# Attention scores in quarter-array products instead of half-array ones, and turned keys without padding

## What was changed

The 128 weight columns of `score_later` are taken in two parts of 64, each with a matmul of its own into 64 partitions of the bank. A product then has 48 rows and 64 columns of weights and covers one quarter of the array, and there are 16 products a tile where there were 8; the moving operand stays 128 columns. The turned keys are stored and loaded as 2 x 48 columns per pair of heads instead of 2 x 64, of which 16 were zeros: two of the four storing DMAs write 16 columns in place of 32. `add_up` then has 48 weight columns in place of 64.

```diff
-    turned_keys = nc.dram_tensor("turned_keys", (TILE, PAIRS, P), F32).ap()
+    turned_keys = nc.dram_tensor("turned_keys", (TILE, PAIRS, 2 * HD), F32).ap()
...
-        k_tok = sb("k_tok", [P, PAIRS, P])
+        k_tok = sb("k_tok", [P, PAIRS, ROWS])
...   keys_by_token, for later tiles
-            return k_tok[:, j, HALF * half:HALF * (half + 1)]
+            return k_tok[:, j, HD * half:HD * (half + 1)]
...   sums, for later tiles
-            return pairs(att_ps[1 - half][half * HALF:(half + 1) * HALF, 0:PAIRS * HD])
+            return pairs(att_ps[1 - half][half_rows(half), 0:PAIRS * HD])
...   store_turned
-                for a in range(BLOCKS):
-                    sp.dma_start(turned_keys[:, :, a * BLOCK:(a + 1) * BLOCK].rearrange("(i b) j f -> i (b j) f", b=BLOCKS),
-                                 turned[a * BLOCK:(a + 1) * BLOCK, :].rearrange("i (c f) -> i c f", f=BLOCK)).then_inc(turned_stored, 16)
+                for a, (first, count) in enumerate(((0, BLOCK), (BLOCK, HD - BLOCK), (HD, BLOCK), (HD + BLOCK, HD - BLOCK))):
+                    sp.dma_start(turned_keys[:, :, first:first + count].rearrange("(i b) j f -> i (b j) f", b=BLOCKS),
+                                 turned[a * BLOCK:(a + 1) * BLOCK, :].rearrange("i (c f) -> i c f", f=BLOCK)[:, :, 0:count]).then_inc(turned_stored, 16)
...   load_keys
-                sp.dma_start(k_tok[:, :, :], turned_keys).then_inc(keys_loaded, 16)
+                sp.dma_start(k_tok[:, :, 0:2 * HD], turned_keys).then_inc(keys_loaded, 16)
...   score_later
-                    for half in range(2):
-                        rows = half_rows(half)
-                        last = nc.tensor.matmul(att_ps[half][:, j * TILE:(j + 1) * TILE], stationary(t)[rows, j, LATE:],
-                                                queries(t)[rows, j, :], start=j == 0, stop=True, skip_group_check=True)
-                        if j == PAIRS - 1:
-                            last.then_inc(scored, 1)
+                    for part in range(2):
+                        for half in range(2):
+                            rows = half_rows(half)
+                            cols = slice(LATE + HALF * part, LATE + HALF * (part + 1))
+                            last = nc.tensor.matmul(att_ps[half][HALF * part:HALF * (part + 1), j * TILE:(j + 1) * TILE],
+                                                    stationary(t)[rows, j, cols], queries(t)[rows, j, :], start=j == 0,
+                                                    stop=True, skip_group_check=True)
+                            if j == PAIRS - 1 and part == 1:
+                                last.then_inc(scored, 1)
```

More of the change, by code:

```diff
@@ L509, in copy_keys @@
                 past(act, u_made, t)
-                nc.scalar.activation(k_tok[:, :, 0:ROWS], banks(t)[2][:, 0:PAIRS * ROWS].rearrange("p (a b) -> p a b", a=PAIRS),
+                nc.scalar.activation(k_tok[:, :, :], banks(t)[2][:, 0:PAIRS * ROWS].rearrange("p (a b) -> p a b", a=PAIRS),
                                      ACT.Copy).then_inc(k_back_copied, 1)
@@ L740, in update_state @@
                 dve.wait_ge(state_placed, 2 * (t - BATCH + 1))
-                nc.vector.tensor_tensor(state[half_rows(half), t % BATCH, :, :], sums(t, half)[0:HD], placed_state(t, half),
+                nc.vector.tensor_tensor(state[half_rows(half), t % BATCH, :, :], sums(t, half), placed_state(t, half),
                                         ALU.add).then_inc(state_made, 1)
```

## The program it belongs to

```python
for t in range(S):
    state = alpha[:, :, t, :, None] * state + np.einsum('bhd,bhe->bhde', k[:, :, t], v[:, :, t])
    y[:, :, t] = np.einsum('bhd,bhde->bhe', q[:, :, t], state)
# x = y, laid out as (3072, 384)
h = x @ w_in;  x = (h * np.clip(h + 3.0, 0.0, 6.0) / 6.0) @ w_out      # first MLP
h = x @ w_in2; r = np.maximum(h, 0.0); out = (r * r) @ w_out2           # second MLP
```

## Baseline

| | before |
|---|---|
| median of 3 runs | 883.53 us (883.47 to 884.11) |
| profiled execution | 883.63 us, span 881.8 us |
| TensorE busy | 875.3 us, 99% of the span, 4968 passes |
| weight loads busy | 721.2 us, 82% |
| VectorE busy | 370.8 us, 42% |
| ScalarE busy | 364.6 us, 41% |
| GpSimd busy | 312.7 us, 35% |
| TensorE clock granted | 0.9 or more of full in every slice |

### One profiled run, no edit

One profiled execution on the slowest core, in us unless ns is written; L12 is line 12 of the kernel. 1 busy time (PEld: TensorE's weight loads), 2 busy tenths in 40 slices (PEclk: granted clock), 3 DMA queues, 4 the chain that ended last, 5 costly groups with the idle time before them and its releaser, 6 DMA issues.

```text
span 881.8 us, 12933 instructions
## 1 busy us (share of the span) xinstructions
PE 875.3 (99%) x4968; PEld 721.2 (82%) x4968; DVE 370.8 (42%) x597; ACT 364.6 (41%) x706; POOL 312.7 (35%) x249
## 2 busy tenths in 40 slices
PE   8999999999999999999999999999999999999998
PEld 8888888888888888888888888888888888888886
DVE  8888566466646754662233321211211211211211
ACT  4765354444435444453444533432433422433322
POOL 2645333334324334342233333232333323233232
PEclk9999999999999999999999999999999999999999
DMA  9633233314322331210133100000100000000001
GB/s 352 258 121 93 77 87 97 108 34 128 101 73 78 91 105 40 70 57 6 37 108 108 36 0 1 36 1 0 37 1 1 36 1 1 36 1 0 36 1 37
DMA packets 56063, 54.91 MB, mean 62 GB/s; under 512 B 37312, under 2 KB 41152, under 8 KB 56000
## 3 DMA queue, kind: packets, MB, share of 16 engines
q1 hardware_dynamic: 56000, 54.07, 19.4%
HBM read 43.17 MB, written 8.91 MB: 59 GB/s over the span
## 4 chain that ended last, share of the span: by engine, by line
PE 97%; DMA 1%; ACT 0%; SPq 0%; issue 0%; ACTq 0%
PE h_ps L965 45%; PE o_ps L978 44%; PE att_ps L873 2%; PE att_ps L917 2%; DMA w_in_raw<-w_in 1%; PE att_ps L884 1%; PE att_ps L936 1%; SPq L345 0%; PE h_ps L904 0%; ACT k_tok L510 0%; PE att_ps L859 0%; SPq L351 0%; PE att_ps L904 0%; SPq L347 0%; ACT squares L498 0%
## 5 line engine op out<-in xcount | busy, mean ns | idle before, releaser
L471 POOL TENSOR_TENSOR g_parts<-h_act,g_parts 128x512 fp32r<-128x512 f32 x192 | 254.8, 1327 | 547.3 <-ACT g_parts L561 547.3
L978 PE MATMUL o_ps<-g_parts,w_out_hi 128*128 128x512 f32 x1152 | 327.0, 389 | 0.0
L965 PE MATMUL h_ps<-x_parts,w_in_hi 128*128 128x512 f32 x1152 | 297.8, 394 | 0.0
L978 PEld LDWEIGHTS o_ps<-g_parts,w_out_hi 128*128 128x128 f32 x1152 | 216.3, 188 | 44.8
L965 PEld LDWEIGHTS h_ps<-x_parts,w_in_hi 128*128 128x128 f32 x1152 | 213.0, 188 | 45.2 <-issue 0.4
L561 ACT ACTIVATE g_parts<-h_act 128x512 fp32r<-128x512 f32 x192 | 121.3, 632 | 271.2 <-PE o_ps L978 224.0
L751 DVE SCALAR_TENSOR_TENSOR h_act<-h_ps,h_gate 128x512 f32<-128x512 f32 x96 | 66.4, 691 | 290.5 <-ACT h_gate L556 290.5
L978 PE MATMUL o_ps<-g_parts,w_out_lo 128*128 128x512 f32 x576 | 165.6, 389 | 0.0
L965 PE MATMUL h_ps<-x_parts,w_in_lo 128*128 128x512 f32 x576 | 161.8, 389 | 0.0
L965 PEld LDWEIGHTS h_ps<-x_parts,w_in_lo 128*128 128x128 f32 x576 | 108.1, 188 | 22.7
L978 PEld LDWEIGHTS o_ps<-g_parts,w_out_lo 128*128 128x128 f32 x576 | 108.1, 188 | 22.4
(11 more groups left out here) (115 smaller groups left out, 461.5 us busy)
## 6 DMA issues: line engine op xcount, KB each, us to landing
inputs<-att_in SPq DMA_DIRECT2D x20, 770.0 KB, 5.9
w_in_raw<-w_in SPq DMA_DIRECT2D x8, 768.0 KB, 8.3
w_out_raw<-w_out SPq DMA_DIRECT2D x8, 768.0 KB, 8.9
inputs<-v_in SPq DMA_DIRECT2D x20, 288.0 KB, 2.8
result<-inputs SPq DMA_DIRECT2D x18, 256.0 KB, 2.3
turned_keys<-x_mid SPq DMA_DIRECT2D x64, 64.0 KB, 2.2
k_tok<-turned_keys SPq DMA_DIRECT2D x16, 256.0 KB, 3.0
x_parts<-tails SPq DMA_DIRECT2D x120, 16.0 KB, 2.3
```

Of the source, the lines that this page charges most:

```text
L471: nc.gpsimd.tensor_tensor(g_parts[:, g % 2, 1, :], h_act[:, g % 2, :], g_parts[:, g % 2, 0, :].bitcast(F32), ALU.subtract).then_inc(g_lo, 1)
L965: last = nc.tensor.matmul(h_ps[g % 2][:, :], w[:, m, cols], x_parts[:, n % 2, part, m, :], start=m == 0 and i == 0, stop=m == KT - 1 and i ...
L978: return nc.tensor.matmul(o_ps[m][:, :], w[:, f, m * P:(m + 1) * P], g_parts[:, g % 2, part, :], start=f == 0 and w is w_out_hi and part = ...
```

## Measured

Run time went down by 0.6%.

The changed kernel takes 878.48 us (878.28 to 878.62, 4 runs) against 883.69 us (883.47 to 884.11, 4 runs, one more than in the table ahead of the change) of the kernel before: 5.2 us less, ratio 0.994 with an interval of 0.9923 to 0.9958. The span fell from 881.8 to 876.8 us. Both profiled executions ran at a granted TensorE clock of 1.0, the level of 2.4 GHz.

What follows compares the result with a forecast made beforehand. TensorE was taken to bound the kernel. Scores at -2 to +2 us over 20 tiles, centred slightly above zero, and sums saving about 1.1 us gave 883.0 us as likeliest, range 880.8 to 888.0.

Steps and rivals of the forecast that it cites:

- TensorE bounds the kernel: Whole kernel: TensorE is busy 99% of the span, its lines make up 97% of the chain, and the change acts inside its stream.
- four quarter products run at once: Scores of later tiles: if four run together, their streams need what the pairs needed, 8 steps of 0.11 us.
- The rival, overlap in pairs alone: Scores: only two quarter passes overlap, 32 make 1.8 us, 0.7 more per tile, 897 us; slower by over 0.2%: 0.30.
- issue and weight loading set a floor of 31 to 34 ns a pass: Scores: per-pass costs taken from late scores (31 ns) and sums (34 ns); 32 passes then cost 1.0 to 1.1 us.
- filling adds up to 0.1 us: Scores of a later tile: up to 0.1 us more on top of 1.0 to 1.1 us, against 1.09 before.
- eight steps of 0.11: Scores of a later tile: the time the streams of the half-row pairs needed, 8 steps of 0.11 us.
- The 119 ns of a pass over the whole array: Whole-array passes with 128 moving columns: about 119 ns each, from 16 in 1.90 us.
- the sums save 0.8 to 1.4 us, about 1.1: Sums of keys and values: 48 weight columns for 64, 0.46 to 0.50 us against 0.55, over 16 blocks.
- The 0.50 us of a block in the first tiles: Sums of the first tiles, with 48 weight columns: 0.46 to 0.50 us, taken as the later sums' new cost.
- the smaller DMAs lie outside the chain: Turned keys' DMAs: they land in 2.2 and 3.0 us and are used a tile later, so outside the chain.

## Afterwards

### Why the prediction was wrong

It forecast 883.0 us, practically no change; the kernel took 878.48 against 883.69. **The main cause of the gain is the score block on TensorE, which bounds the kernel: its 32 quarter-array passes take 0.92 us a tile where 16 half-array passes took 1.09, and the late scores behind them 0.47 in place of 0.49, 20 times over. The largest part, 0.10 us a tile, is a pause between the two that is gone, because both now divide the array alike; another 0.05 us is the first weight load of the block, which is half as wide. With the scores' part of the change alone the kernel took 879.91 us against 883.84.** With the other part alone, 48 weight columns in place of 64 for the sums, it took 882.05 us.

Two words are used below. Passes on different parts of the array start a few ns apart, as a group, and a step is the distance from one group to the next. The form is the division of the array: 64x128 is two parts of 64 rows and 128 columns, 64x64 four quarters.

**That TensorE bounds the kernel, and the terms are read from its stream: right.** The 40 stretches of attention in TensorE's stream became 5.33 us shorter in sum (59.10 to 53.77) and the time fell by 5.2.

**That four quarter products run at once and need what two half-array ones needed: right.** Groups of four follow one another at 0.109 us, where pairs did at 0.112. The rival, overlap in pairs alone with 897 us, did not come about. With the products so ordered that neighbours offer two quarters and not four, the kernel took 888.13 us, 9.65 more than with four; it was not more because from the fifth pair on TensorE started passes of the other two quarters ahead of their turn.

**That issue and weight loading set a floor of 31 to 34 ns a pass, so 32 passes cost 1.0 to 1.1 us, plus up to 0.1 of filling: wrong, and this is the step that failed.** They cost 0.92 us. The 31 and 34 ns were whole blocks of 16 passes divided by 16, first step and end included, taken as a cost of each pass; the steps within them are 0.045 and 0.058 us a pair, 23 and 29 ns a pass. And the loads of the products in a group overlap as their streams do: the four passes of a group start 6 to 7 ns apart, and the group then costs the larger of one load and one stream. The sums show it: with 64 weight columns and only 32 moving ones in place of 48, pairs still came at 0.058 us; with 48 weight columns and 48 moving ones they come at 0.045. A step with 64 columns of weights and 128 moving ones is set by the stream, at 0.109 us, four passes or two.

**That filling adds up to 0.1 us against the 1.09: wrong in its sign, and the second half of that step.** Filling was in the 1.09 us already, and it shrank. Eight steps of 0.112 us make 0.90; the rest of the 1.09 was about 0.10 at the start and 0.10 at the end. At the start, the first load has no stream to hide behind: the first step took 0.21 us with 128 columns of weights and takes 0.16 with 64. At the end, TensorE had to go from the 64x128 form of the scores to the 64x64 form of the late ones, and the next pass came 0.21 us after the last pair; now both have one form and it comes after 0.11. Giving the late scores the 64x128 form, so that nothing changed between them and the unchanged scores, brought that gap from 0.21 to 0.11 us, and giving it to them behind the quarter-array scores brought it back to 0.22. The Trainium skill states the rule in TensorEngine Tiling (Array Packing), Key Properties: a change of tiling mode, not merely of tile, drains TensorE. These traces agree in so far as each change cost a pause of 0.10 us; that the engine empties in it, they do not show. Behind the pause the first load of the late scores was exposed as well: their first step took 0.080 us and takes 0.043, of which 0.014 went again at their end; that is the 0.02 us that they gained. The prediction put the change of form at nothing. It had the 1.09 us and named eight steps of 0.11, which leave 0.2 us over; 0.15 of those were won. The 119 ns of a pass over the whole array are a block divided by 16 as well; those passes follow one another at 112 ns.

**That the sums save 0.8 to 1.4 us, about 1.1: right in kind, small in size.** They took 0.55 us and take 0.46, so 16 blocks save 1.4 to 1.5 us. The 0.50 us of a block in the first tiles, which set the lower end, contain a first step of 0.080 us with an exposed load; in the later tiles the sums follow products of the same form, and their first step is 0.042.

**That the smaller DMAs lie outside the chain: right.** The read of the keys now lands in 3.6 us, where it took 3.0, and the stretches of attention became 3.84 us shorter with the scores' part alone and 1.50 with the keys' part alone, together the 5.33 of the whole change.

Put right, the sum reads: 20 x (0.053 at the start + 0.100 at the change of form + 0.015 in the six steps between + 0.023 in the late scores) = 3.8 us, and 16 x 0.093 = 1.5 us; 5.3 us together.

### What to carry to other kernels

Divide the cost of a block of small matmuls by its steps before pricing a change to it: what exceeds the number of steps times the length of one was, here, an exposed first load and a change of the array's division, and that can be won when the stream cannot. Give neighbouring small products the same division of the array, even if this makes more instructions, and put those that share none of its parts next to one another, so that a whole group costs one step. In these kernels a step cost the larger of the weight load and the stream, so trim the weights' columns where the moving operand is shorter than they are.

### What the runs showed of the hardware

- Passes of a group that use different quarters start 6 to 7 ns apart: 32 passes in 0.92 us, 29 ns each, where passes over the whole array with 128 moving columns follow one another at 112 ns.
- Changing the division of the array cost a pause of 0.10 us between 64x128 and 64x64, in either direction (0.21 and 0.22 us in place of 0.11). Behind it the first step was longer by the load that nothing hid: 0.037 us for 48 columns (0.080 in place of 0.043) and 0.051 for 65 (0.094 in place of 0.043).
- At the start of a block of scores the first step took 0.213 us with 128 columns of weights and 0.160 with 64, both with 128 moving columns; later steps took 0.112 and 0.109.
- TensorE started passes out of program order: with the loop over the column parts outermost, late scores started at 162.91 us and the last scores at 163.22. The Trainium skill, TensorE: Matmul & The Clock Gate, Part 3, says that matmuls start and end in program order; for their starts this trace differs. Ends are modelled in the profile, so it can say nothing of those.
- With 64 columns of weights, 32 and 48 moving columns cost the same: 0.54 and 0.55 us for 16 passes.
